# The first search's levels in PSUM, the next search's tests later, bank waits by reader

**Profiler page.** One profiled execution on the slowest core, in us unless ns is written; L12 is line 12 of the kernel. 1 busy time (PEld: TensorE's weight loads), 2 busy tenths in 40 slices (PEclk: granted clock), 3 DMA queues, 4 the chain that ended last, 5 costly groups with the idle time before them and its releaser, 6 DMA issues.

```text
span 892.1 us, 17736 instructions
## 1 busy us (share of the span) xinstructions
PE 815.9 (91%) x6536; PEld 781.4 (88%) x6536; DVE 531.5 (60%) x1351; ACT 295.0 (33%) x554; POOL 132.5 (15%) x155
## 2 busy tenths in 40 slices
PE   3999999942499999999999999999999999999994
PEld 2999999931499999999999999999999999999994
DVE  6578787777757645764674576457656742652221
ACT  4345545420313421342143125213421432342221
POOL 4334333332100110101010101101010101101001
PEclk9999999975599999999999999999999999999998
DMA  6678778332401400320130014003201300230000
GB/s 114 130 147 170 167 151 170 86 98 72 141 1 49 121 23 2 102 68 22 47 103 18 22 47 121 22 0 97 71 22 47 103 18 23 82 88 23 1 1 22
DMA packets 135458, 62.63 MB, mean 70 GB/s; under 512 B 115120, under 2 KB 128688, under 8 KB 135408
## 3 DMA queue, kind: packets, MB, share of 16 engines
q1 hardware_dynamic: 132720, 53.31, 25.1%
q0 software_dynamic: 2688, 8.65, 2.7%
HBM read 52.90 MB, written 9.04 MB: 69 GB/s over the span
## 4 chain that ended last, share of the span: by engine, by line
PE 86%; DVE 9%; issue 2%; ACT 1%; DMA 1%; POOL 1%; ACTq 0%; DVEq 0%; SPq 0%; POOLq 0%
PE ps L1217 37%; PE psOut L1262 13%; PE ps L1239 12%; PE psI L465 5%; PE psR L1176 3%; PE psS L454 3%; PE psT L436 3%; PE psJ L471 2%; PE psX L497 2%; DVE shared L835 2%; PE psE L446 1%; PE psU L481 1%; PE psX L490 1%; PE psR L1205 1%; DVE theta L831 1%
## 5 line engine op out<-in xcount | busy, mean ns | idle before, releaser
L1217 PE MATMUL ps<-x_hi,Wgv 128*128 128x384 f32 x960 | 265.9, 341 | 0.2
L1217 PE MATMUL ps<-x_lo,Wgv 128*128 128x384 f32 x576 | 193.7, 336 | 0.0
L1217 PEld LDWEIGHTS ps<-x_hi,Wgv 128*128 128x128 f32 x960 | 175.2, 188 | 0.9 <-DVE x_lo L938 0.9
L1262 PE MATMUL psOut<-Wo,h_hi 128*128 128x320 f32 x576 | 127.8, 308 | 0.0
L1074 ACT ACTIVATE h_hi<-ps 128x384 fp32r<-128x384 f32 x96 | 47.2, 492 | 208.1 <-DVE ps L945 208.1
L1217 PEld LDWEIGHTS ps<-x_lo,Wgv 128*128 128x128 f32 x576 | 108.3, 188 | 0.0
L1239 PE MATMUL ps<-h_hi,W 128*128 128x384 f32 x384 | 105.1, 344 | 0.0
L1262 PEld LDWEIGHTS psOut<-Wo,h_hi 128*128 128x128 f32 x576 | 98.9, 188 | 0.0
L1217 PE MATMUL ps<-x_hi,W 128*128 128x384 f32 x320 | 89.9, 346 | 7.3 <-DVE h_lo L950 6.7
L1262 PE MATMUL psOut<-Wo,h_lo 128*128 128x320 f32 x288 | 88.9, 309 | 0.0
L945 DVE TENSOR_TENSOR ps<-prod,ps 128x384 f32<-128x384 f32 x96 | 53.6, 559 | 43.6 <-PE ps L1217 41.3
(11 more groups left out here) (181 smaller groups left out, 1247.0 us busy)
## 6 DMA issues: line engine op xcount, KB each, us to landing
raw<-in_moe_w_dram SPq DMA_DIRECT2D x16, 512.0 KB, 4.0
raw<-in_moe_w_dram SPq DMA_DIRECT2D x16, 480.0 KB, 3.7
raw<-in_moe_w_dram SPq DMA_DIRECT2D x16, 256.0 KB, 3.9
q_raw<-in_q_dram SPq DMA_DIRECT2D x24, 160.0 KB, 2.7
k_raw<-in_k_dram SPq DMA_DIRECT2D x24, 160.0 KB, 3.1
v_aug<-in_v_dram SPq DMA_DIRECT2D x24, 160.0 KB, 3.5
o_raw<-in_o_gate_dram SPq DMA_DIRECT2D x24, 160.0 KB, 3.5
x_dram<-x_sb SPq DMA_DIRECT2D x24, 160.0 KB, 2.0
```

Of the source, the lines that this page charges most:

```text
L1217: ins = pe.matmul(out_ap, parts(w, cols), x[:, a, :], start=(k == 0), stop=(k == len(passes) - 1))
L1262: ins = pe.matmul(psOut[t][:, 0:DM], x[:, PS + s, cols], Wo[:, f, w, :], start=(f == 0 and n == 0), stop=(f == M2 - 1 and n == 2))
```

**Starting point.**

| what | value |
|---|---|
| time, median of 3 runs (lowest to highest) | 893.87 us (893.85 to 896.25) |
| the profiled execution: its time, its span | 893.91 us, 892.1 us |
| mean granted TensorE clock, share of full | 0.965 |
| busy: PE (matmul), DVE, ACT, POOL | 815.9, 531.5, 295.0, 132.5 us |
| chain that ended last, by engine | PE 86%, DVE 9%, issue 2% |
| DVE L835 x2 (a pass's tests), 63 levels, first search | 3.41 and 1.80 us |
| DVE L835 x2, 31 levels, first search | 1.00, 3.02 and 1.00 us |
| DVE L831 (a pass's levels), first search, in order | 0.31, 2.33, 2.08, 0.30 and 0.30 us |
| first gather issued; first product of an expert | 227.64 us; 238.66 us |

**Computes.**

```python
logits = x @ w_gate                     # 3072 tokens, 8 experts
order = np.argsort(-logits.flatten())
for idx in order:
    tok, e = (int(idx) // E, int(idx) % E)
    if assigned[tok] >= 0 or counts[e] >= cap:
        continue
    assigned[tok] = e
    counts[e] += 1
for e in range(E):
    mask = assigned == e
    h = np.maximum(x[mask] @ w1[e], 0.0)
    out[mask] = h @ w2[e]
gate = 1.0 / (1.0 + np.exp(-(x @ w_gate)))
return gate * (x @ w_val) @ w_out
```

**Patch.** The first search keeps its levels in a PSUM bank (`psOut[0]`): the first pass's are copied there, and those of later passes are written there. Inside the loop the tests of the next search's first pass move from block f = 10, ahead of that block's product, to behind the products of the last two blocks, one half behind each. A first-layer product of the next expert that takes over a gate's bank waits for the sigmoid that read it (`sig_ready`) and no longer for the product's low part. The best expert of each token is found for 23 tiles while the last tile's logits are on their way, and then for the last tile alone; the tables that were made there (`prepare`) are made in attention tile 1. The ranks' products wait for `cand` alone, and two small DVE operations go behind it. The third block of x is padded to 128 columns with zeros, so a memset of PSUM goes.

```diff
--- before
+++ after
@@ -100,7 +100,8 @@
     den = sb("den", [P, H], F32)
     rden = sb("rden", [P, H], F32)
     gate = sb("gate", [P, H, D], F32)
-    x_sb = sb("x_sb", [P, XS, DM], F32)
+
+    x_sb = sb("x_sb", [P, XS, 3 * P], F32)
     xT = sb("xT", [P, 3, P], F32)
 
     psT, psE, psI, psJ, psU, psX = [pb(n) for n in ("psT", "psE", "psI", "psJ", "psU", "psX")]
...
@@ -242,7 +243,6 @@
             dve.tensor_scalar(dbeta[:, c, :], ident[0:BH, 0:BH], beta[:, c:c + 1], None, ALU.mult).then_inc(s_dbeta, 1)
         dve.memset(C[:, :, :], 0.0).then_inc(s_zero, 1)
         dve.memset(psU[:, :], 0.0).then_inc(s_zero, 1)
-        dve.memset(psX[:, :], 0.0).then_inc(s_zero, 1)
         dve.wait_ge(s_wT, 2)
         for n, dst in enumerate((W_INT, W_ST)):
             src = psS[n][:, 0:NC * BH].rearrange("p (c b h) -> p b c h", c=NC, b=B)
...
@@ -324,8 +324,13 @@
                 copy_logits(ct - 1)
             if piece_at.get(ct) in halves:
                 split_piece_lo(dve, piece_at[ct])
-        prepare(dve)
-        copy_logits(CT - 1)
+            if ct == 1:
+                prepare(dve)
+        dve.wait_ge(lg_copied, CT - 1)
+
+    def last_logits(dve):
+        dve.wait_ge(lg_done, CT)
+        dve.tensor_copy(logits[:, CT - 1, :], psX[:, 3 * P:3 * P + E]).then_inc(lg_copied, 1)
         dve.wait_ge(lg_copied, CT)
 
     def scalar(act):
@@ -395,6 +400,9 @@
         pool.memset(expL[:, :, :].bitcast(F32), 0.0).then_inc(s_rows, 1)
         pool.memset(expR[:, :, :, :].bitcast(F32), 0.0).then_inc(s_rows, 1)
         pool.memset(v_aug[:, :, :, D:DV], 1.0).then_inc(s_init, 1)
+        pool.memset(x_sb[:, :, DM:], 0.0).then_inc(s_init, 1)
+        pool.wait_ge(s_init, 5)
+        pool.memset(wr[TAIL:P, 2, :], 0.0).then_inc(s_init, 1)
 
         def weigh_v(ct):
             j = ct % R
...
@@ -486,21 +494,20 @@
             need(pe, xt_copied, ct)
             need(pe, lg_copied, ct)
             for a in range(3):
-                cols = slice(a * P, min((a + 1) * P, DM))
-                ins = pe.transpose(psX[0:cols.stop - cols.start, a * P:(a + 1) * P], x_sb[:, ct % XS, cols], ident[:, :])
+                cols = slice(a * P, (a + 1) * P)
+                ins = pe.transpose(psX[:, cols], x_sb[:, ct % XS, cols], ident[:, :])
             ins.then_inc(xt_done, 1)
 
         def route_logits(ct):
             pe.wait_ge(xt_copied, ct + 1)
             for a in range(3):
-                rows = min(P, DM - a * P)
-                ins = pe.matmul(psX[:, 3 * P:3 * P + E], xT[0:rows, a, :], wr[0:rows, a, :], start=(a == 0), stop=(a == 2))
+                ins = pe.matmul(psX[:, 3 * P:3 * P + E], xT[:, a, :], wr[:, a, :], start=(a == 0), stop=(a == 2))
             ins.then_inc(lg_done, 1)
 
         pe.wait_ge(const["ready"], const["ident_count"])
         pe.wait_ge(s_init, 2)
         turn_qk(0, 0)
-        pe.wait_ge(s_init, 4)
+        pe.wait_ge(s_init, 6)
         pe.wait_ge(const["ready"], const["count"])
         pe.wait_ge(s_wexp, 1)
         for n, src in enumerate((wint, wst)):
...
@@ -805,22 +812,35 @@
             step(ins)
             dve.wait_ge(r_chain, r * per_routing[0] + local[0])
 
-        def choose(r, half):
-
+        early_links = [0]
+
+        def early_link(r, ins):
+            early_links[0] += 1
+            ins.then_inc(early_chain, 1)
+            dve.wait_ge(early_chain, early_links[0])
+
+        def choose(r, half, link, ts=slice(0, NT)):
+
+            n = ts.stop - ts.start
+            if half == 0:
+                link(r, dve.tensor_reduce(best[:, ts], logits[:, ts, :], AX.X, ALU.max))
+                link(r, dve.tensor_tensor(sel[:, ts, :], logits[:, ts, :], best[:, ts].unsqueeze(2).to_broadcast([P, n, E]),
+                                          ALU.is_equal))
+                link(r, dve.tensor_tensor(sel[:, ts, :], sel[:, ts, :], act8[:, ts, :], ALU.mult))
+            else:
+                link(r, dve.tensor_reduce(top[:, ts], sel[:, ts, :], AX.X, ALU.max))
+                link(r, dve.tensor_scalar(top[:, ts], top[:, ts], 0.5, None, ALU.max))
+                dve.tensor_tensor(pref[:, ts, :], sel[:, ts, :], top[:, ts].unsqueeze(2).to_broadcast([P, n, E]),
+                                  ALU.is_equal).then_inc(pref_ready, 1)
+
+        def choose_all(r, half):
             if half == 0:
                 local[0] = 0
-                link(r, dve.tensor_reduce(best[:, :], logits[:, :, :], AX.X, ALU.max))
-                link(r, dve.tensor_tensor(sel[:, :, :], logits[:, :, :], best[:, :].unsqueeze(2).to_broadcast([P, NT, E]),
-                                          ALU.is_equal))
-                link(r, dve.tensor_tensor(sel[:, :, :], sel[:, :, :], act8[:, :, :], ALU.mult))
-            else:
-                link(r, dve.tensor_reduce(top[:, :], sel[:, :, :], AX.X, ALU.max))
-                link(r, dve.tensor_scalar(top[:, :], top[:, :], 0.5, None, ALU.max))
-                dve.tensor_tensor(prefs, sel[:, :, :], top[:, :].unsqueeze(2).to_broadcast([P, NT, E]),
-                                  ALU.is_equal).then_inc(pref_ready, 1)
+            choose(r, half, link)
+            if half == 1:
                 link(r, dve.memset(base[:, :], 0))
 
-        def thresholds(r, n):
+        def thresholds(r, n, halves=(0, 1)):
 
             w = LEVELS[n].stop - LEVELS[n].start
             if n == 0:
@@ -828,9 +848,16 @@
                 levels = thr_tab[:, 0, LEVELS[0]]
             else:
                 levels = theta[:, LEVELS[n]]
+            if isinstance(r, int) and r == 0:
+
+                levels = psOut[0][:, LEVELS[n]].bitcast(I32)
+                if n == 0:
+                    dve.tensor_copy(levels, thr_tab[:, 0, LEVELS[0]]).then_inc(first_levels, 1)
+                    dve.wait_ge(first_levels, 1)
+            if n > 0:
                 link(r, dve.tensor_scalar(levels, thr_tab[:, n, LEVELS[n]], base[:, 0:1], to_float[:, 0:1], ALU.bitwise_or,
                                           ALU.bitwise_xor))
-            for half in range(2):
+            for half in halves:
                 ts = slice(half * NT // 2, (half + 1) * NT // 2)
                 dve.tensor_tensor(above[:, ts, LEVELS[n]], best[:, ts].unsqueeze(2).to_broadcast([P, NT // 2, w]),
                                   levels.bitcast(F32).unsqueeze(1).to_broadcast([P, NT // 2, w]),
@@ -863,8 +890,9 @@
             link(r, dve.tensor_reduce(first[:, :], tied[:, :], AX.X, ALU.max))
             dve.tensor_scalar(e_idx[:, :], first[:, :], -1.0, float(E), ALU.mult, ALU.add).then_inc(e_ready, 1)
             link(r, dve.memset(cand[:, NT:], 0.0))
-            link(r, dve.tensor_reduce(cand[:, 0:NT], prefs, AX.X, ALU.max))
-            dve.tensor_scalar(away[:, :], cand[:, :], -4096.0, 4096.0, ALU.mult, ALU.add).then_inc(cand_ready, 1)
+            dve.tensor_reduce(cand[:, 0:NT], prefs, AX.X, ALU.max).then_inc(cand_ready, 1)
+            dve.wait_ge(cand_ready, r + 1)
+            link(r, dve.tensor_scalar(away[:, :], cand[:, :], -4096.0, 4096.0, ALU.mult, ALU.add))
 
         def members(r):
 
@@ -875,14 +903,14 @@
             link(r, dve.tensor_reduce(first[:, :], tied[:, :], AX.X, ALU.max))
             dve.tensor_scalar(e_idx[:, :], first[:, :], -1.0, float(E), ALU.mult, ALU.add).then_inc(e_ready, 1)
             link(r, dve.tensor_scalar(closing[:, :], e_rank[:, :], first[:, 0:1], None, ALU.is_equal))
-            step(dve.tensor_tensor(still_open[:, :], still_open[:, :], closing[:, :], ALU.subtract))
             close = closing[:, :].unsqueeze(1).to_broadcast([P, NT, E])
             link(r, dve.tensor_tensor(sel[:, :, :], prefs, close, ALU.mult))
             link(r, dve.tensor_reduce(chooser[:, :], sel[:, :, :], AX.X, ALU.max))
             step(dve.scalar_tensor_tensor(cand[:, 0:NT], best[:, :], tau, chooser[:, :], ALU.is_gt, ALU.mult))
-            link(r, dve.scalar_tensor_tensor(cand[:, NT:], best[:, :], tau, chooser[:, :], ALU.is_equal, ALU.mult))
-            dve.tensor_scalar(away[:, :], cand[:, :], -4096.0, 4096.0, ALU.mult, ALU.add).then_inc(cand_ready, 1)
-
+            dve.scalar_tensor_tensor(cand[:, NT:], best[:, :], tau, chooser[:, :], ALU.is_equal, ALU.mult).then_inc(cand_ready, 1)
+            dve.wait_ge(cand_ready, r + 1)
+            step(dve.tensor_scalar(away[:, :], cand[:, :], -4096.0, 4096.0, ALU.mult, ALU.add))
+            step(dve.tensor_tensor(still_open[:, :], still_open[:, :], closing[:, :], ALU.subtract))
             link(r, dve.scalar_tensor_tensor(logits[:, :, :], close, -1e30, logits[:, :, :], ALU.mult, ALU.add))
 
         def slots(r):
@@ -974,9 +1002,7 @@
                     if n == NPASS + 4:
                         token_ids(r)
                     if more is True and n in (NPASS + 6, NPASS + 7):
-                        choose(r + 1, n - NPASS - 6)
-                    if more is True and n == NPASS + 9:
-                        thresholds(r + 1, 0)
+                        choose_all(r + 1, n - NPASS - 6)
 
             n = 0
```

(39 more changed lines are left out.)

**Outcome.** Change in run time: -2.2%.

The kernel after takes 875.3 us (873.39 to 876.16, 4 runs), against 893.86 us before (median of 4 runs). The ratio of the runs is 0.9779, with a 95% interval of 0.9761 to 0.9797, which is 18.1 to 21.4 us less. The profiled execution after took 873.39 us, the lowest of the four, so its span is some 2 us shorter than a usual one.

What follows compares the result with a forecast made beforehand. The prediction took TensorE as nearly gapless from the first expert's products on, and the first search as wholly on the path. Gains of 6.7 + 4.8 - 0.4 = 11.1 us gave 882.8 us, between 879.5 and 887.0.

Steps and rivals of the forecast that it cites:

- gap at the end of six experts: TensorE's six waits for a product's low part in the expert loop, all 6.7 us counted as gained.
- first search, from the first tests to the token numbers: In the first search, levels in PSUM save 7.4 us and about 3.5 us is given back: 3.9 us.
- from the last logits to the first tests: Ahead of the first search, 23 tiles done early take about 0.9 us off 2.4 us, after 0.2 us for copying levels.
- tables made in attention tile 1: Making the tables during attention tile 1 was to cost about 0.4 us.
- held operations of the search: First search: VectorE operations between SBUF tiles wait until a GpSimd instruction ends; levels took 2.33 us and not 0.30.
- frees half the bank waits: Expert loop: half the bank waits freed, counted with the tests moved behind the products as one gain of 6.7 us.
- The digit's update: First search, L853: still reads SBUF twice, runs into GpSimd's instructions and gives about 3.5 us back.
- GpSimd's instructions keep their times: First search: GpSimd's instructions stay where they were, so the earlier update gives back all the first pass's gain, within 3.5 us.
- weight loads and gather move with the search: After the first search: weight loads and gather hang on it and move with it; no separate size given.

**Why the prediction was right in its main mechanisms and too small in the sum.**

The main cause of the measured outcome is the gap of TensorE at the end of each of six experts, which the change closes: with the tests and the bank waits both put back the kernel took 884.56 us in place of 875.3 us, and an expert 81.75 us in place of 80.37 us, 8.3 us in all. The levels of the first search in PSUM come second: with them back in SBUF the search took 5.6 us more, and the kernel 880.7 us. The third part, 3.5 us, lies in the router's products, and the forecast did not have it.

| part | forecast, us | measured, us |
|---|---|---|
| gap at the end of six experts | 6.7 | 6 x 1.38 = 8.3 |
| ranks' products start earlier, in six experts | 0 | 6 x 0.25 = 1.5 |
| first search, from the first tests to the token numbers | 3.9 | 36.35 - 30.88 = 5.5 |
| from the last logits to the first tests | 0.9 | 2.39 - 1.72 = 0.7 |
| tables made in attention tile 1 | -0.4 | about 0 |
| router's products on 128 rows, 24 tiles | 0 | 150.35 - 146.89 = 3.5 |
| sum | 11.1 | 19.5; by the ratio 18.1 to 21.4, by the medians 18.6 |

The forecast was 882.8 us, between 879.5 and 887.0 us, and the measured 875.3 us lies under that range. The direction was right and so were the causes given for the gap and for the held operations of the search. What failed is the size of the sum. Its largest failing is a term left at nothing without a reason, the padding of x, worth 3.5 us; the ranks' products, 1.5 us, were left out too. The gap and the search were each sized 1.6 us too small. One by one:

- **The padding of x was left out of the sum.** TensorE is busy without a pause in the attention, and the router's three products had one on 64 rows between products on 128 rows. From their start to the next transposes took 0.85 us, and 0.69 us with 128 rows throughout. With the padding alone, on the kernel before, the time fell from 894.78 to 890.46 us, and the 24 tiles took 3.2 us less. With the short product kept but moved behind the scores, which are on 64 rows too, the 0.69 us came as well, the tiles took 3.6 us less, and the time was 892.31 us. So it is the change of rows that costs: in that kernel, with the same products in another order, 0.26 us a tile from the scores to the next transposes (1.94 to 1.68 us). The Trainium skill, "TensorEngine Tiling (Array Packing)", Key Properties, says that changing the tiling mode drains TensorE. The traces fit that: the cost stands where the profile's form goes from `64*128` to `128*128` or back; a drain as such no row shows.
- **The gap was priced by the idle time in the row of the wait (6.7 us in six).** The cause was right: the low part of block 10's product (the product less its rounded high part) came late, since VectorE stood ahead of that product until the gathered rows were transposed, and then made tests for 1.80 us and a split of weights for 0.95 us. But the starts of TensorE's products around the wait lay 1.42 us apart where it is 0.14 us in the kernel after, the product behind them came 0.10 us later as well, and the period of an expert changed by 1.38 us.
- **The change of the bank waits ("frees half the bank waits") was counted with the moved tests as one gain; either is enough.** With the bank waits alone put back the kernel took 873.85 us, with the tests alone put back 874.51 us, and an expert 80.38 and 80.35 us. With the tests moved, the low part is written at 386.2 us, and the product that would wait for it starts at 387.68 us. With the bank waits changed, nothing reads the late low part until one product later.
- **The digit's update, a small VectorE operation of each pass that reads two SBUF tiles, was to give 3.5 us of the search back; it gave 2.4 us.** It was held as forecast: 0.52, 0.99 and 1.34 us in place of 0.16 us, each time until a GpSimd instruction ended. The failed step is "GpSimd's instructions keep their times": freed of VectorE's tests, its first two splits took 1.81 us each and not 2.34 us, so the first pass lost 0.36 us to them and not all its gain. Of the 1.6 us by which the search was sized too small this is 1.1 us; 0.3 us more is the update's own hold in the kernel before (0.46 us), which was not credited, and 0.2 us the way from the last update to the token numbers (9.37 to 9.21 us). With the levels back in SBUF the search took 36.46 us, as before. The Trainium skill, "SBUF — State Buffer", Who interferes with whom, says that the pair of ports which VectorE shares with GpSimd is an exclusive lock, and that an instruction of VectorE with at most one input in SBUF, outside the modes that use both ports, does not contend. The traces agree: the tests with levels in PSUM took 1.79 us under GpSimd's splits, those with two SBUF inputs 3.41 us.
- **The earlier signal for the ranks' products was left out of the sum.** TensorE is the pace there, and it waited in its own queue for the candidates. The ranks' product started 0.47 us after the product before it, and 0.18 us after the change. TensorE's timeline before:

```profile
440.43 0.34 PE L1217 MATMUL ps<-x_lo,Wgv 128*128 128x384 f32 x1
...
440.90 0.20 PE L1187 MATMUL psR<-cand,ones_bf 128*128 128x48 bf16 x1
```

and after:

```profile
426.34 0.34 PE L1249 MATMUL ps<-x_lo,Wgv 128*128 128x384 f32 x1
...
426.52 0.20 PE L1219 MATMUL psR<-cand,ones_bf 128*128 128x48 bf16 x1
```

  The period shows it nearly in isolation: 82.0 us before, 81.75 us with tests and bank waits as before but the new order of the candidates. No kernel was run with this edit alone.
- **The tables in attention tile 1 cost nothing that lasts.** Four tiles on, the distance from the first tile's x was 26.2 us, and 26.3 us in the kernel with the padding alone, which makes the tables after the attention.

The agreement of the sum with the ratio is partly luck, for the profiled execution holds three more parts that the table leaves out. Together with the table they give 20.7 us, where the span fell by 20.6 us:

- 3.3 us gained: TensorE's first transposes fell from 0.69 to 0.41 us a pair at 25 us of the span, where before they were slow until 33 us, and the first tile's x came that much earlier. A kernel with the same attention and only the levels in SBUF was slow until past 32 us, so it is not shown to be the change's.
- 0.8 us lost: from the last tile's x to the last logits took 3.68 us, and 2.87 before. The six router products there took 1.45 us after, at a granted clock of 0.50 (1.2 GHz) between 178 and 182 us, and 0.93 before, at 0.95 between 184 and 188 us. In the six other kernels this way took 3.29 to 3.78 us; what sets it no run shows.
- 1.3 us lost: from the token numbers to the transposes of the gathered rows took 9.76 us, and 9.34 before, and the first expert's products started at a granted clock of 0.50 for 5.6 us, where before it was 3.8 us at 0.53. The latter cost 0.9 us by the start of a common later product (9.44 us after the first one, 8.51 before); with the same products this took 8.51 to 9.53 us in the eight kernels. The forecast had weight loads and gather move with the search; that held but for this.

How often other executions have these parts is not known.

**What to carry to other kernels.**

Where TensorE is never idle, read the start-to-start distances of its small products: a product on 64 rows between products on 128 rows cost 0.16 us a tile here against the padded form, and putting it next to other products on 64 rows gained 0.26 us without any padding. Price a wait by the period of the loop, not by the idle time in its row: 1.11 us of idle time was worth 1.38 us. Where one engine runs beside a serial chain of VectorE, give the operations of the chain one operand in PSUM, as the levels and tests here, and look for the next one that still reads SBUF twice, since it takes up part of the held time; the digit's update with an operand in PSUM was not run.

**What the runs showed of the hardware that was not expected.**

TensorE's first products ran at about half speed for a time that differed from kernel to kernel, also between two with the same instructions there. A pair of transposes took 0.69 us until 24 us of the span in one kernel and until past 32 us in another, and 0.38 to 0.44 us from there on. The granted clock stands at 1.00 in both stretches, so no row here shows what held it. The three kernels that were early, of eight, have nothing in common that the others lack: the whole change, the padding alone on the kernel before, and the whole change with the tests put back.

GpSimd is held too. Its splits of 768 columns took 2.32 to 2.36 us beside VectorE's tests with two SBUF inputs, and 1.81 us beside tests with levels in PSUM.
